# Input tiles used as they are loaded, and transposed by head in quarter products

**Trace summary.** One profiled execution on the slowest core, in us unless ns is written; L12 is line 12 of the kernel. 1 busy time (PEld: TensorE's weight loads), 2 busy tenths in 40 slices (PEclk: granted clock), 3 DMA queues, 4 the chain that ended last, 5 costly groups with the idle time before them and its releaser, 6 DMA issues.

```text
span 1441.7 us, 19990 instructions
## 1 busy us (share of the span) xinstructions
PE 1429.1 (99%) x7870; PEld 1163.3 (81%) x7870; DVE 778.0 (54%) x1258; ACT 527.9 (37%) x973; POOL 88.1 (6%) x77
## 2 busy tenths in 40 slices
PE   8999999999999999999999999999999999999999
PEld 6699777777777777777888888888888888888887
DVE  5874333333333333333766656666666656757655
ACT  7843333333333323233433333333333333334332
POOL 4711000002020000023000000000000000000000
PEclk9999999999999999999999999999999999999999
DMA  8731010102020202011211001010010101000000
GB/s 261 256 100 59 1 45 1 45 0 74 0 74 1 74 0 74 1 59 59 73 44 59 1 1 58 0 58 0 0 58 0 58 0 38 31 5 30 15 1 30
DMA packets 37304, 62.88 MB, mean 44 GB/s; under 512 B 4336, under 2 KB 27888, under 8 KB 34288
## 3 DMA queue, kind: packets, MB, share of 16 engines
q1 hardware_dynamic: 36960, 61.81, 12.9%
q10 hardware_dynamic: 272, 0.07, 0.0%
HBM read 39.85 MB, written 22.02 MB: 43 GB/s over the span
## 4 chain that ended last, share of the span: by engine, by line
PE 98%; ACT 2%; DVE 0%; issue 0%; POOL 0%; POOLq 0%
PE bank L25 31%; PE bank L26 30%; PE bank L27 30%; PE bank L572 3%; ACT xt L785 1%; ACT a L789 1%; PE bank L534 1%; PE bank L548 1%; PE bank L561 1%; PE bank L522 0%; PE bank L494 0%; PE bank L579 0%; PE bank L595 0%; DVE sum L1038 0%; ACT st L816 0%
## 5 line engine op out<-in xcount | busy, mean ns | idle before, releaser
L1128 DVE TENSOR_TENSOR ab<-ab,bank 128x512 f32<-128x512 f32 (+1 forms) x108 | 70.9, 656 | 248.4 <-PE bank L27 232.1
L942 ACT CAST gh<-g 128x512 fp32r<-128x512 f32 (+1 forms) x144 | 86.0, 597 | 307.1 <-DVE g L1191 307.1
L25 PE MATMUL bank<-abh,wo 128*128 128x512 f32 (+1 forms) x432 | 165.6, 383 | 0.0
L26 PE MATMUL bank<-abl,wo 128*128 128x512 f32 (+1 forms) x432 | 163.2, 378 | 0.0
L27 PE MATMUL bank<-abh,wo 128*128 128x512 f32 (+1 forms) x432 | 162.9, 377 | 0.0
L25 PE MATMUL bank<-ath,swh 128*128 128x512 f32 x384 | 149.4, 389 | 0.0
L26 PE MATMUL bank<-atl,swh 128*128 128x512 f32 x384 | 149.4, 389 | 0.0
L27 PE MATMUL bank<-ath,swl 128*128 128x512 f32 x384 | 149.4, 389 | 0.0
L1173 DVE TENSOR_TENSOR gl<-g,gh 128x512 fp32r<-128x512 f32 (+1 forms) x144 | 95.3, 662 | 87.1 <-ACT gh L942 86.9
L948 ACT ACTIVATE third<-bank 128x512 f32<-128x512 f32 (+1 forms) x144 | 82.6, 573 | 153.4 <-PE bank L27 153.3
L1179 DVE TENSOR_SCALAR mask<-third 128x512 uint8<-128x512 f32 (+1 forms) x144 | 59.2, 411 | 144.6 <-ACT third L948 144.6
(11 more groups left out here) (146 smaller groups left out, 2856.5 us busy)
## 6 DMA issues: line engine op xcount, KB each, us to landing
x_stage<-in_x_dram SPq DMA_DIRECT2D x32, 256.0 KB, 5.3
x_d<-y SPq DMA_DIRECT2D x8, 1024.0 KB, 5.0
x_raw<-x_d SPq DMA_DIRECT2D x8, 1024.0 KB, 6.2
out_dram<-y SPq DMA_DIRECT2D x7, 1024.0 KB, 4.5
at_d<-at SPq DMA_DIRECT2D x8, 512.0 KB, 3.1
at_raw<-at_d SPq DMA_DIRECT2D x8, 512.0 KB, 5.7
stage<-in_moe_w_in_dram SPq DMA_DIRECT2D x16, 256.0 KB, 4.4
stage<-in_moe_w_out_dram SPq DMA_DIRECT2D x16, 256.0 KB, 4.6
```

Of the source, the lines that this page charges most:

```text
L25: pe.matmul(out, w_hi, m_hi, start=first, stop=False)
L26: pe.matmul(out, w_hi, m_lo, start=False, stop=False)
L942: act.copy(gh[(first_g + f) % 3][:, 0:n], g[f % 2][:, 0:n]).then_inc(g_high, 1)
L1128: dve.tensor_tensor(ab[:, 0:n], ab[:, 0:n], hidden_bank(idx, f, 1)[:, 0:n], ALU.mult).then_inc(ab_done, 1)
```

**Starting point.**

| what | value |
|---|---|
| time, median of 3 | 1442.6 us (1442.49 to 1443.07) |
| the profiled execution's own time | 1443.49 us |
| its span in the profile | 1441.7 us |
| PE busy in the span | 1429.1 us (99%) |
| DVE, ACT, POOL busy | 778.0, 527.9, 88.1 us |
| of the 10 us from 30.00: PE, DVE, ACT, POOL busy | 8.63, 9.16, 9.09, 6.14 us |
| of the 10 us from 90.00: PE, DVE, ACT, POOL busy | 10.00, 7.67, 4.24, 0.00 us |
| granted TensorE clock in all stretches read | 1.00 |

**Task.**

```python
def _attn_ref(x, state):                    # x 8,8,512,64; state 8,8,32,64
    B, H, S, D = x.shape
    scale = 1.0 / np.sqrt(D)
    scores = scale * np.matmul(x, state.transpose(0, 1, 3, 2))
    a = softmax(scores)                     # written out, with 1e-9 in the sum
    xread = np.matmul(a, state)
    scores2 = scale * np.matmul(state, x.transpose(0, 1, 3, 2))
    a2 = softmax(scores2)
    sread = np.matmul(a2, x)
    return np.concatenate([xread, sread], axis=2)

def reference(...):
    x = attn_out.transpose(0, 2, 1, 3).reshape(B * S, H * D)
    x = ((x @ w_a) * (x @ w_b)) @ w_out     # 512 -> 1536 -> 512
    h = x @ w_in                            # 512 -> 2048
    return (h - np.tanh(h)) @ w_out2        # 2048 -> 512
```

**Patch.** x is loaded straight into four tiles in the order in which it arrives; the staging tiles and POOL's copies are gone. A load of batch i waits for the state reads of batch i - 4 (before: for POOL's copies of batch i - 2). The transposes become ordinary products of a piece of x with the identity: for batch 0 one head and 128 tokens at a time (128 rows, 64 columns), for the other batches a quarter of the array at a time (64 rows, 64 columns), four pieces side by side that write two banks at once. ScalarE's copies put their columns back in order. The transposes of the state softmax wait for both of its halves at once, and fill one bank after the other. The state reads take x in the new order.

```diff
--- before.py
+++ after.py
@@ -75,7 +75,7 @@
         ident_zero, ident_ready = sem("ident_zero"), sem("ident_ready")
         s_loaded = [sem(f"s_loaded_{g}") for g in range(3)]
         stt_copied = sem("stt_copied")
-        x_loaded, x_ready = [[sem(f"x_loaded_{r}_{u}") for u in range(KC)] for r in range(2)], sem("x_ready")
+        x_loaded = [[sem(f"x_loaded_{r}_{u}") for u in range(KC)] for r in range(4)]
         wab_loaded = [sem(f"wab_loaded_{c}") for c in range(NCH)]
         ring_mm, xt_copied = sem("ring_mm"), sem("xt_copied")
         st_mm, st_copied = sem("st_mm"), sem("st_copied")
@@ -145,7 +145,7 @@
 
 
         first = ExitStack()
-        x_stage1 = sb(first, "x_stage1", [P, H, QC, D])
+        x_sb1 = sb(first, "x_sb1", [P, H, QC, D])
         first.close()
         first = ExitStack()
         swh, swl = [None, None], [None, None]
@@ -159,9 +159,9 @@
 
 
         attn = ExitStack()
-        x_sb2, x_sb0 = sb(attn, "x_sb2", [P, QC, H, D]), sb(attn, "x_sb0", [P, QC, H, D])
-        x_stage = [sb(attn, "x_stage0", [P, H, QC, D]), x_stage1]
-        x_sb = [x_sb0, sb(attn, "x_sb1", [P, QC, H, D]), x_sb2]
+        x_sb0, x_sb2 = sb(attn, "x_sb0", [P, H, QC, D]), sb(attn, "x_sb2", [P, H, QC, D])
+        pad1 = sb(attn, "attn_pad", [P, H, QC, D])
+        x_sb = [x_sb0, x_sb1, x_sb2, sb(attn, "x_sb3", [P, H, QC, D])]
         xt = sb(attn, "xt", [P, KC, S])
         st = sb(attn, "st", [P, 2, S])
         a2 = sb(attn, "a2", [P, 2, S])
@@ -267,10 +267,11 @@
                     if i == 1:
 
                         sp.wait_ge(x_loaded[0][u], 16)
-                    elif i > 1:
-                        sp.wait_ge(x_ready, KC * (i - 2) + u + 1)
-                    sp.dma_start(x_stage[i % 2][:, 2 * u:2 * u + 2, :, :].rearrange("p h c d -> p h (c d)"),
-                                 x_v[i, :, 2 * u:2 * u + 2, :]).then_inc(x_loaded[i % 2][u], 16)
+                    elif i > 3 and u == 0:
+
+                        sp.wait_ge(sread_mm, 2 * (i - 3))
+                    sp.dma_start(x_sb[i % 4][:, 2 * u:2 * u + 2, :, :].rearrange("p h c d -> p h (c d)"),
+                                 x_v[i, :, 2 * u:2 * u + 2, :]).then_inc(x_loaded[i % 4][u], 16)
 
             def load_wab(c):
                 sp.dma_start(wab[:, c, :, 0, :], wa_v[:, c, :, :]).then_inc(wab_loaded[c], 16)
@@ -294,9 +295,10 @@
             load_x(2)
             for b in range(B // 2, B):
                 load_state(b)
+            load_x(3)
             for i in range(1, B + 1):
-                if i + 2 < B:
-                    load_x(i + 2)
+                if i + 3 < B:
+                    load_x(i + 3)
                 if i in (2, 4):
                     load_wab(i // 2 - 1)
                 if i in (3, 4):
@@ -397,15 +399,6 @@
             pool.affine_select(out=ident[:, :], in_=ident[:, :], compare_op=ALU.not_equal, fill=1.0, base=0,
                                pattern=[[-1, P]], channel_multiplier=1).then_inc(ident_ready, 1)
 
-            def unstage(i):
-                for u in range(KC):
-                    pool.wait_ge(x_loaded[i % 2][u], 16 * (i // 2 + 1))
-                    if i > 2:
-                        pool.wait_ge(sread_mm, 2 * (i - 2))
-                    hs = slice(2 * u, 2 * u + 2)
-                    pool.tensor_copy(x_sb[i % 3][:, :, hs, :].rearrange("p c h d -> p h c d"),
-                                     x_stage[i % 2][:, hs, :, :]).then_inc(x_ready, 1)
-
             def normalise(i):
                 pool.wait_ge(inv1_ready, i + 1)
                 v = a1[i % 2][:, :, :].rearrange("p c (h n) -> p (c h) n", n=NS)
@@ -427,8 +420,6 @@
                 round_wo(k)
                 wo_remainder(k)
 
-            for i in range(3):
-                unstage(i)
             for i in range(1, B - 1):
 
                 if i > 4:
@@ -436,8 +427,6 @@
                 normalise(i - 1)
                 if i > 4:
                     wo_remainder(i - 5)
-                if i + 2 < B:
-                    unstage(i + 2)
             round_wo(2)
 
             pool.wait_ge(max1_done, 2 * B - 3)
@@ -487,13 +476,33 @@
                 mm.then_inc(ring_mm, 1)
 
             def x_transposes(i, us):
+
                 for u in us:
-                    pe.wait_ge(x_ready, KC * i + u + 1)
+                    pe.wait_ge(x_loaded[i % 4][u], 16 * (i // 4 + 1))
                     ring_wait(("x", i, u))
                     for c in range(QC):
-                        mm = pe.transpose(bank_of(("x", i, u))[:, c * P:(c + 1) * P],
-                                          x_sb[i % 3][:, c, 2 * u:2 * u + 2, :].rearrange("p h d -> p (h d)"), ident[:, :])
+                        for e in range(2):
+                            mm = pe.matmul(bank_of(("x", i, u))[e * D:(e + 1) * D, c * P:(c + 1) * P],
+                                           x_sb[i % 4][:, 2 * u + e, c, :], ident[:, :], start=True, stop=True)
                     mm.then_inc(ring_mm, 1)
+
+            def x_quarters(i):
+
+
+                for m in range(2):
+                    for u in (2 * m, 2 * m + 1):
+                        pe.wait_ge(x_loaded[i % 4][u], 16 * (i // 4 + 1))
+                        ring_wait(("x", i, u))
+                    for k in range(2 * QC):
+                        u, c = 2 * m + k // QC, k % QC
+                        for r in range(2):
+                            rows = slice(r * D, (r + 1) * D)
+                            for e in range(2):
+                                mm = pe.matmul(bank_of(("x", i, 2 * m + r))[e * D:(e + 1) * D, k * D:(k + 1) * D],
+                                               x_sb[i % 4][rows, 2 * u + e, c, :], ident[rows, rows],
+                                               start=True, stop=True)
+                            if k == 2 * QC - 1:
+                                mm.then_inc(ring_mm, 1)
 
             def read_transpose(j):
                 pe.wait_ge(reads_scaled, 2 * (j + 1))
@@ -524,17 +533,15 @@
                     mm.then_inc(ring_mm, 1)
 
             def a2_transposes(j):
+                pe.wait_ge(exp2_done, 2 * (j + 1))
                 for half in range(2):
                     ring_wait(("a2", j, half))
-                for e in range(2):
-
-                    pe.wait_ge(exp2_done, 2 * j + e + 1)
-                    for c in range(QC):
-                        at_col = (c % 2) * HN + e * P
-                        mm = pe.transpose(bank_of(("a2", j, c // 2))[:, at_col:at_col + P],
-                                          a2[:, e, c * P:(c + 1) * P], ident[:, :])
-                        if e == 1 and c % 2 == 1:
-                            mm.then_inc(ring_mm, 1)
+                    for c in (2 * half, 2 * half + 1):
+                        for e in range(2):
+                            at_col = (c % 2) * HN + e * P
+                            mm = pe.transpose(bank_of(("a2", j, half))[:, at_col:at_col + P],
+                                              a2[:, e, c * P:(c + 1) * P], ident[:, :])
+                    mm.then_inc(ring_mm, 1)
 
             def scores(i):
                 pe.wait_ge(stt_copied, 1 if i == 0 else 2 + i // 4)
@@ -559,7 +566,7 @@
                         for u in range(KC):
                             head = e * P + u * NS
                             mm = pe.matmul(read_ps[u * NS:(u + 1) * NS, e * D:(e + 1) * D], a2t[:, c, head:head + NS],
-                                           x_sb[j % 3][:, c, 2 * u + e, :], start=(c == 0), stop=(c == QC - 1))
+                                           x_sb[j % 4][:, 2 * u + e, c, :], start=(c == 0), stop=(c == QC - 1))
                     mm.then_inc(sread_mm, 1)
 
             def state_products(k):
@@ -584,7 +591,7 @@
                         state_transposes(0)
                         x_transposes(0, (2, 3))
                     else:
-                        x_transposes(i, range(KC))
+                        x_quarters(i)
                     if i in (1, 2):
                         state_transposes(i)
                 if 0 < i < B:
@@ -782,7 +789,13 @@
             def copy_x(i, u):
                 key = ("x", i, u)
                 act.wait_ge(ring_mm, ring_count(key))
-                act.copy(xt[:, u, :], bank_of(key)[:, :]).then_inc(xt_copied, 1)
+                if i == 0:
+                    act.copy(xt[:, u, :], bank_of(key)[:, :]).then_inc(xt_copied, 1)
+                else:
+
+                    m, r = u // 2, u % 2
+                    act.copy(xt[:, 2 * m:2 * m + 2, :].rearrange("p u (c r q) -> p r (u c) q", c=QC, r=2)[:, r, :, :],
+                             bank_of(key)[:, :].rearrange("p (k q) -> p k q", q=D)).then_inc(xt_copied, 1)
 
             def exp_states(i, e):
                 act.wait_ge(bias2_ready, 2 * i + e + 1)
@@ -866,7 +879,6 @@
                 if f < 3:
 
                     act.wait_ge(sread_mm, 2 * B)
-                    act.wait_ge(x_ready, KC * B)
                     act.wait_ge(wc_high, f)
                 else:
```

**Estimate beforehand.** The prediction took the attention stage's chain of waits as the bound: +0.85 for the first copy and -0.55 for the join give +0.3 a batch, +1.8 over six; with +0.8 at the start, +2.6: 1445.2 us, range 1441.8 to 1449.5.

**Outcome.** Slower: a run takes 1.3% more time than it did.

The kernel with the change took 1461.64 us (median of 4 runs, 1460.35 to 1463.51), against 1442.57 us before in the same comparison: 1.0131 times the time, with a 95% interval of 1.0120 to 1.0143. It is 19.1 us slower. The profiled execution took 1461.26 us, with a span of 1459.2 us.

What follows compares the result with a forecast made beforehand.

Steps and rivals of the forecast that it cites:

- What bounds the stage: Attention stage, about the first 65 us: a chain of waits on ScalarE and TensorE, repeating every 7.6 us, sets its end.
- POOL off the path: Attention stage: POOL's copies are not in the chain of waits, so deleting them saves nothing there.
- The joined softmax saves 0.55 us a batch: Attention batches: the third x copy (0.48 us) and the gap behind it leave the chain, about 0.55 us a batch.
- A batch's quarter products take 2.5 us: Transposes of x on TensorE: 128 loads a batch, taken as 2.5 us, between 1.7 and about 3.
- the first copy comes 1.45 us after their start: First x copy of a batch: waits 1.25 us for half the products plus 0.2 latency, instead of 0.60: +0.85 us.
- +0.3: Attention stage: net loss in us a batch, over six batches +1.8 us.
- The start: First batch, in TensorE's warm-up: each transpose costs two products of two passes, 0.2 to 1.4 us later, say +0.8.
- 1.7 us if four tiles overlap fully, about 3 us if load and product alternate inside a tile: Quarter products on TensorE: the two estimates for a batch's 128 loads, 32 per tile; 2.5 us was taken.
- the case of no loss: Attention stage: tiles overlap fully, first half takes 0.85 us, each batch gains 0.1, start loses little: 1442.3 us.

**Why the prediction was wrong.**

**Main cause.** The change gives TensorE 466 matmul and load records a batch in place of 242, and TensorE ran out of instructions. Six breaks inside the transposes of x, at every second or third border of 256 instructions, sum to 12.9 us; each ended 1.4 to 1.5 us after the next 16 KB of code had landed by DMA. The code of a block, the 256 instructions between two borders, set out only after TensorE had entered the block before it (0.71 to 3.65 us after, in these six), and TensorE got through those blocks in 2.2 to 4.5 us; in the change no break followed a block of 4.7 us or more. In and behind the three longest breaks the clock was at half for 3.4 us each, which cost about 4 us in all (an estimate from the same rows at full clock: 80 products in 2.41 us where 64 take 1.09, eight score transposes in 1.69 where eight take 0.87 without the fall). With the later start of the first batch (0.6 us) that is 17.5 of the 17.7 us by which the attention ends later in the profiled execution; the agreement is closer than it deserves, since some of each break falls into slack and the 0.16 us a batch below are not in it. With the loads, the buffers and the joined softmax of the change kept but the records a batch brought back to 242, the breaks were gone and the kernel took 1441.95 us. With the kernel before and 224 records of products that nothing uses added to each batch from the second on, breaks came at the same kind of border (2.03, 0.85 and 1.80 us) and the kernel took 1457.12 us.

The Trainium skill, page "Runtime: NRT & Kernel Launch", section "Instruction fetch mechanics", says that an engine's code is refilled in blocks of 16 KiB, 256 instructions, by a DMA queue of its own, and that crossing a block's border is mostly hidden. The trace agrees on the block; in this stage six crossings were not hidden and cost 0.69 to 3.61 us each.

**What bounds the stage, and POOL off the path: right.** A batch was a chain of ScalarE's copies and softmax and TensorE's products, and POOL's copies were not in it. With as few records as before, and those copies gone, the whole kernel ran at 0.9989 of the old time.

**The joined softmax saves 0.55 us a batch: right in kind, too large.** The third x copy left the chain. With the old number of transposes a batch took 7.27 us instead of 7.61, 0.34 us less; the join was not tried by itself.

**A batch's quarter products take 2.5 us, and the first copy comes 1.45 us after their start: too large.** They took 1.97 us and the copy came after 1.20 us (21.66 to 22.86). A batch without a break took 7.77 us (with the later loads of x left out), 0.16 us more than before, where +0.3 was forecast. The start lost 0.60 us (scores at 10.13 instead of 9.53), where 0.8 was forecast.

**The step that failed.** The sum took the 128 loads of a batch as time in the array only: "1.7 us if four tiles overlap fully, about 3 us if load and product alternate inside a tile", and chose between the two. That the instructions are there when the array wants them was never asked: the wait for code was put at nothing, and it measured 12.9 us, and the half clock that came with it cost about 4 us more. So neither the range of 1441.8 to 1449.5 us nor the case of no loss, at 1442.3 us, held the outcome. A second gap, smaller: the prediction followed only the chain of before. The transposes of the scores stand behind those of x on TensorE, and the way through VectorE back to the ring's banks needs 5.3 us from the end of the x products to the next batch's (49.79 to 55.06 in a run that transposed all batches one head and 128 tokens at a time). With 1.7 to 2 us of x products that leaves 0.3 to 0.6 us of slack in a batch of 7.6, an estimate from these rows; little of the breaks could hide in it.

**What to carry to other kernels.**

Count a stage's instructions per microsecond as well as their array time: side-by-side tiles hold the array time and multiply the instructions, and here 466 records in 7.8 us were too many where 242 in 7.6 us were not. The mean is not the whole of it: look for the shortest time of 256 instructions in a row, which was 2.2 us here. Time called "issue" in the middle of a run of like instructions, at equal distances in the count of instructions, was late code here; the number of packets on the instruction queue and their landing times show it. Busy DMA engines can hold a packet up further: the latest one started 7.3 us after the block before its own.

**What the runs showed of the hardware.**

- TensorE restarted 1.24 to 1.59 us after the landing of a code packet, in the 16 breaks of over 0.5 us in four kernels, with the DMA engines busy or nearly idle. Of the first 16 borders of 256 records in each of the six kernels none was passed sooner than 1.24 us after the landing of its packet.
- Code came one block ahead and no more: of the first 30 packets of each kernel none started earlier than 42 records before TensorE reached the block ahead of the packet's own.
- In the change six blocks of 256 records that took 2.2 to 4.5 us were followed by a break and seven of 4.7 to 6.9 us were not. In two other runs a break followed a block of 6.7 and 6.8 us, whose packets started 5.5 and 7.3 us after the blocks did.
- Breaks came with nearly idle DMA engines too (0.69 us, with 23 GB/s ahead of it). With the later loads of x left out two breaks of 3.00 and 3.61 us shrank to 0.54 us and none, and three others did not shrink.
- After idle times of 2.47, 3.00 and 3.61 us, or late in them, the clock fell to half for 3.4 us; of three idle times of about 2 us in other runs (2.02, 2.03 and 2.14) the stretch of the first shows 0.83 and those of the others 1.00.
- Four 64 x 64 tiles took 128 loads and products in 1.97 us, and 64 loads and products by head (128 x 64) took 3.64 us: half as many records, nearly twice the time.
